# Softcapped attention and a two-layer MLP on one core: one MLP pass instead of two laid beside the attention

## The chip, the cores and the metric

One core of one Trainium2 chip. The metric is the device time of the whole program in microseconds (us). TensorE (PE) does the matmuls, VectorE (DVE), ScalarE (ACT) and GpSimd (POOL) the elementwise work, SyncE (SP) issues the transfers. Each engine runs its own queue in order and waits on semaphores, and the program writes every queue out by hand.

## The reference

```python
# q, k, v: (2, 12, 448, 64) float32; cap = 30
scores = cap * np.tanh(np.matmul(q, k.transpose(0, 1, 3, 2)) / 8.0 / cap)
attn = softmax(scores)                        # over the last axis
x = np.matmul(attn, v)                        # then (2 * 448, 768)
# first layer, w_in (768, 2048), w_out (2048, 768)
h = x @ w_in;  g = np.where(h > 0, h, np.exp(np.minimum(h, 0)) - 1);  x = g @ w_out
# second layer, weights of its own
h = x @ w_in2; g = np.maximum(0.01 * h, h);                           return g @ w_out2
```

Each of the 448 rows of a batch needs all 12 heads of its own batch before its first layer can begin, and nothing of the other batch.

## The kernel before

**Attention.** It runs in 48 slots k, two for each of the 24 heads: slot k is half a head, 2 tiles of 112 queries by 448 keys. A slot passes through a pipeline of steps s. `score(k)` on PE makes four matmuls of 448 columns in step k-1. In step k ACT takes the tanh of them (`tanh`, L330), and DVE finds the row maxima (`maxima`, L416). In step k+1 ACT takes two exps (`exp`, L340). In step k+2 PE transposes the slot in 8 small matmuls (`transposes`, L556), ACT copies the result out rounded (`p_high`, L349) and DVE writes the remainder (`p_low`, L423). Every second step, s odd, PE multiplies a finished head h by its values, 8 matmuls (`values`, L581 and L582), and one step later DVE adds the halves up (`take_o`, L440 and L442). The reciprocals of the row sums are spread over the partitions by 4 small PE matmuls (`spread_inv`, L568), and DVE multiplies by them (`scale_x`, L449). For heads 12 and up both stand in the odd steps s = 2h+7. POOL splits the inputs into a rounded part and a remainder (`split_qk`, `split_v`, `x_parts`).

**Waits that matter here.** `score(k)` waits for `tanh` of slot k-1, which empties the one pair of score banks. `values(h)` for h above 12 waits for `scale_x(h-1)` (`pe.wait_ge(x_scaled, h)`), because the products and the spread reciprocals of the second batch share one bank. In an odd step s, so, PE makes the transposes of slot s-2, the spread reciprocals of head (s-7)/2, and at the end `values` of head (s-5)/2, and this last one waits for the `scale_x` of that same step. DVE's order in the step is `maxima(s)`, then the MLP units after the first of the step before, `p_low(s-2)`, a reciprocal, `scale_x`, and the first unit of this step. ACT's order is `tanh(s)`, `exp(s-1)`, the units after the first of the step before, `p_high(s-2)`, and the first unit of this step.

**MLP.** It is cut into 128 units: 4 passes (one layer of one batch each) of 32 units (16 of the first product, `hidden`, and 16 of the second, `output`). A unit is 18 matmuls of 448 columns (6 blocks in 3 products, L587 to L589) with 384 KB of weights. Its weights go from SP's transfer (`load_w`) to ACT's rounded copy (`w_high`, L357) and POOL's remainder (`split_w`, L289), both of which work 3 units ahead. A `hidden` unit also costs ACT two instructions in the first layer (L365, L367; one, L369, in the second) and DVE three (L456 or L459, L461, L463). Three PSUM banks rotate over the tiles.

**How the two are laid together.** `units_at(s)` gives each of the steps 30 to 54 its share of the first `MIXED` units. In a step, the first unit stands before `score(s+1)` on PE, the second before `values`, the others after it. Five of the six blocks of units 0 and 1 are made early, in steps 24 to 29 (`EARLY`), so each of the two has only its last block, 3 matmuls, in the mixed steps. All other units follow after step 54, one after another. The weights of units 3 to 5 are asked for by SP in step 29, behind the `load_v` of that step. That `load_v` waits for POOL's split of an earlier head (`v_split`).

```python
pe.wait_ge(x_scaled, h)                 # values(h), h > 12
pe.wait_ge(tanh_done, k)                # score(k), k >= 3
sp.wait_ge(v_split, h - 1)              # load_v(h), ahead of load_w(3)
```

**Passes.** `layer_of` and `batch_of` give a pass its layer and batch. A pass of the first layer leaves its output in `x_hi` and `x_lo` of its batch, where the second layer reads it.

Of the kernel before, what the change touches and what calls it, by code (L numbers as in the profile page):

```python
# [12 lines left out]
BATCH, HEADS, SEQ, HD = 2, 12, 448, 64  # L13
# [8 lines left out]
FC = D_FF // P  # L22
# [3 lines left out]
PASS_UNITS = 2 * MAT_UNITS  # L26
# [14 lines left out]
EARLY = {24: ((0, (0, 1)),), 25: ((0, (2, 3)),), 26: ((1, (0, 1)),), 27: ((1, (2, 3)),), 28: ((0, (4,)),), 29: ((1, (4,)),)}  # L41
FIRST_STEP = 30
STEPS = 55
MIXED = 2 * PASS_UNITS

ONE_BANK = NHEAD // 2
MLP_BANKS = 3
# [3 lines left out]
def units_at(s):  # L51

    n = STEPS - FIRST_STEP
    lo = max(0, s - FIRST_STEP) * MIXED // n
    hi = max(0, s + 1 - FIRST_STEP) * MIXED // n
    us = list(range(lo, hi))
# [5 lines left out]


def layer_of(pas):
    return pas % 2


def batch_of(pas):
    return pas // 2


def dram_unit(u):

    return layer_of(u // PASS_UNITS) * PASS_UNITS + u % PASS_UNITS
# [10 lines left out]
def build(nc, qT, kT, v, w, cap, out):  # L85
    with ExitStack() as ctx:
# [6 lines left out]
        def sem(name):  # L93
            return ctx.enter_context(nc.semaphore(name))
# [46 lines left out]
        def tile_no(pas, i):  # L141
            return pas * PASS_TILES + i

        def tile_bank(pas, i):
            j = tile_no(pas, i) % MLP_BANKS
            return mlp_ps[:, j, 0:SEQ] if j < 2 else o_ps[:, 1, 0:SEQ]
# [18 lines left out]
        tile_read, y_hi_done = sem("tile_read"), sem("y_hi_done")  # L165
# [5 lines left out]
        def _(sp):  # L171
# [24 lines left out]
            def unit(u):  # L196
                pas, r = divmod(u, PASS_UNITS)
                load_w(u + AHEAD + RAW)
                if layer_of(pas) and r - MAT_UNITS in TILE_END:
                    t, batch = TILE_END[r - MAT_UNITS], batch_of(pas)  # L200
                    n = batch * KC + t
                    sp.wait_ge(tile_read, tile_no(pas, FC + t) + 1)
                    sp.dma_start(out[t, :, batch * SEQ:(batch + 1) * SEQ], y_out[:, n % Y_BUFS, :]
                                 ).then_inc(y_stored[n % Y_BUFS], 16)
# [28 lines left out]
            for us in units_at(STEPS - 1)[1:]:  # L233
                for u in us:
                    unit(u)
            for u in range(MIXED, UNITS):
                unit(u)
# [4 lines left out]
        def _(pool):  # L242
# [42 lines left out]
            def split_w(u):  # L285
                if u >= UNITS:
                    return
                pool.wait_ge(w_hi_done, u + 1)
                pool.tensor_tensor(w_lo[:, u % RING, :], w_raw[:, u % RAW, :], w_hi[:, u % RING, :].bitcast(F32),  # L289
                                   ALU.subtract).then_inc(w_split, 1)  # L290
# [25 lines left out]
            for us in units_at(STEPS - 1)[1:]:  # L316
                for u in us:
                    split_w(u + AHEAD)
            for u in range(MIXED, UNITS):
                split_w(u + AHEAD)  # L320

        @block.scalar
        def _(act):
# [35 lines left out]
            def hidden(pas, f):  # L359
                b, ps = f % 2, tile_bank(pas, f)  # L360
                act.wait_ge(unit_done, pas * PASS_UNITS + f + 1)
                if pas or f >= 2:
                    act.wait_ge(g_done, pas * FC + f - 1)
                if layer_of(pas) == 0:
                    nc.scalar.activation(act_g[:, b, :], ps, ACT.Relu, scale=-1.0).then_inc(relu_done, 1)  # L365
                    act.wait_ge(relu_done, batch_of(pas) * FC + f + 1)
                    nc.scalar.activation(act_g[:, b, :], act_g[:, b, :], ACT.Exp, scale=-1.0).then_inc(act_done, 1)  # L367
                else:
                    nc.scalar.activation(act_g[:, b, :], ps, ACT.Copy, scale=LEAK).then_inc(act_done, 1)  # L369

            def output(pas, t):
                act.wait_ge(unit_done, pas * PASS_UNITS + MAT_UNITS + ((t + 1) * FC - 1) // UB + 1)
                nc.scalar.activation(x_hi[:, KC * batch_of(pas) + t, :], tile_bank(pas, FC + t), ACT.Copy
                                     ).then_inc(y_hi_done, 1)

            def unit(u):
                pas, r = divmod(u, PASS_UNITS)
                if r < MAT_UNITS:
                    hidden(pas, r)
                elif r - MAT_UNITS in TILE_END and layer_of(pas) == 0:  # L380
                    output(pas, TILE_END[r - MAT_UNITS])
                if u + AHEAD < UNITS:
                    w_high(u + AHEAD)
# [19 lines left out]
            for us in units_at(STEPS - 1)[1:]:  # L403
                for u in us:
                    unit(u)
            for u in range(MIXED, UNITS):
                unit(u)

        @block.vector
        def _(dve):  # L410
# [66 lines left out]
            def unit(u):  # L477
                pas, r = divmod(u, PASS_UNITS)
                if r < MAT_UNITS:
                    hidden(pas, r)  # L480
                elif r - MAT_UNITS in TILE_END:
                    output(pas, TILE_END[r - MAT_UNITS])
# [36 lines left out]
            for us in units_at(STEPS - 1)[1:]:  # L519
                for u in us:  # L520
                    unit(u)
            for u in range(MIXED, UNITS):
                unit(u)

        @block.tensor
        def _(pe):
# [58 lines left out]
            def product(dst, r, c, hi, lo, start, stop):  # L585
                blk = slice(c * P, (c + 1) * P)
                nc.tensor.matmul(dst, w_hi[:, r, blk], hi, start=start, stop=False)  # L587
                nc.tensor.matmul(dst, w_hi[:, r, blk], lo, start=False, stop=False)  # L588
                return nc.tensor.matmul(dst, w_lo[:, r, blk], hi, start=False, stop=stop)  # L589

            def bank_free(pas, i):
                j = tile_no(pas, i)
                if j < 2:
                    pe.wait_ge(p_lo_done, ALONE_P)
                elif j == 2:
                    pe.wait_ge(x_scaled, ONE_BANK)
                else:
                    pe.wait_ge(tile_read, j - 2)

            def hidden(pas, f, chunks):  # L600
                u, base = pas * PASS_UNITS + f, KC * batch_of(pas)
                pe.wait_ge(w_split, u + 1)
                bank_free(pas, f)
                for c in chunks:
                    if f < 2 or pas == 0:
                        if layer_of(pas) == 0:
                            pe.wait_ge(x_lo_done, base + c + 1)
                        else:
                            pe.wait_ge(tile_read, tile_no(pas - 1, FC + c) + 1)
                    last = product(tile_bank(pas, f), u % RING, c, x_hi[:, base + c, :], x_lo[:, base + c, :], c == 0,  # L610
                                   c == KC - 1)
                if KC - 1 in chunks:
                    last.then_inc(unit_done, 1)
# [14 lines left out]
            def unit(u):  # L628
                pas, r = divmod(u, PASS_UNITS)
                if r < MAT_UNITS:  # L630
                    done = early_chunks(u)
                    hidden(pas, r, [c for c in range(KC) if c not in done])
                else:
                    output(pas, r - MAT_UNITS)
# [3 lines left out]
            for s in range(STEPS):  # L638
                before_scores, before_values, after_values = units_at(s)
                if 2 <= s <= SLOTS + 1:  # L640
                    transposes(s - 2)
                for h in range(NHEAD):
                    if s == inv_step(h):
                        spread_inv(h)
                for u in before_scores:
                    unit(u)
                if s + 1 < SLOTS:
                    score(s + 1)
                for u in before_values:
                    unit(u)  # L650
                if s % 2 == 1 and 0 <= (s - 5) // 2 < NHEAD:
                    values((s - 5) // 2)
                for u, chunks in EARLY.get(s, ()):
                    hidden(0, u, chunks)
                for u in after_values:
                    unit(u)
# [34 lines left out]
```

## Time and profile before

| | |
|---|---|
| median of 3 runs | 636.35 us (635.9 to 636.58) |
| the profiled execution | 635.71 us, of which the span is 633.7 us |
| PE busy | 608.3 us, 96% of the span |
| DVE, ACT, POOL busy | 294.4, 302.1, 364.6 us |
| mean granted PE clock | 0.997 of full |

The span runs from the first instruction to the last. All durations below are of the one profiled execution. Matmuls overlap in the pipeline, so one of 448 columns shows about 370 ns while the next starts some 205 ns after it. The cost of a group of them is read from start to start, not from its busy time. The steps 0 to 29 fill the first 113 us, the mixed steps 30 to 54 the stretch to about 370 us, and the rest is MLP alone.

### The profile page before, as it was taken

The numbers are of one execution on the slowest core, as the hardware profiler recorded it, in microseconds if no ns is written. First come the engines' busy times: TensorE is split into PE (matmuls) and PEld (weight loads), VectorE is DVE, ScalarE is ACT, GpSimd is POOL, SyncE is SP. The second block draws the span as 40 slices with busy tenths as digits, with TensorE's granted clock in tenths as the row PEclk, the third lists the DMA queues.
The fourth block names the chain that finished last, engine by engine and source line by source line (L and its number), as shares of the span: only waits on it lengthen the run. The fifth ranks groups of instructions, "written<-read, shape, count | busy, mean of one in ns | idle before, by whom it ended". The sixth has DMA issues, their size and how long they took to land.

```text
span 633.7 us, 8630 instructions
## 1 busy us (share of the span) xinstructions
PE 608.3 (96%) x3168; PEld 547.3 (86%) x3168; DVE 294.4 (46%) x561; ACT 302.1 (48%) x526; POOL 364.6 (58%) x323
## 2 busy tenths in 40 slices
PE   4888799999999999999999999999999999999998
PEld 3676688899999999999999999999999999999997
DVE  5899888876653324567561100455300025551000
ACT  5999887866654444555432221554422323332220
POOL 6778987675764764645447454445635444555450
PEclk9999999999999999999999999999999999999999
DMA  5353322543342423322324334233334233334420
GB/s 159 101 157 88 79 83 73 173 129 103 113 123 88 123 84 87 103 80 83 98 80 138 121 122 128 76 106 118 106 119 120 81 99 105 119 101 141 132 85 29
DMA packets 30329, 67.40 MB, mean 106 GB/s; under 512 B 3536, under 2 KB 13904, under 8 KB 30288
## 3 DMA queue, kind: packets, MB, share of 16 engines
q1 hardware_dynamic: 30288, 66.86, 35.1%
q8 instruction: 25, 0.41, 0.3%
q14 instruction: 16, 0.13, 0.1%
HBM read 64.09 MB, written 2.75 MB: 105 GB/s over the span
## 4 chain that ended last, share of the span: by engine, by line
PE 86%; DVE 6%; ACT 3%; issue 2%; POOL 1%; DMA 0%; SPq 0%; POOLq 0%; ACTq 0%
PE mlp_ps L587 17%; PE mlp_ps L588 17%; PE mlp_ps L589 17%; PE o_ps L587 8%; PE o_ps L588 8%; PE o_ps L589 8%; PE probs_t L556 3%; PE o_ps L581 2%; PE o_ps L582 2%; DVE p_lo L423 2%; DVE soft L416 2%; PE scores L542 2%; PE scores L543 1%; ACT soft L340 1%; ACT p_hi L349 1%
## 5 line engine op out<-in xcount | busy, mean ns | idle before, releaser
L289 POOL TENSOR_TENSOR w_lo<-w_raw,w_hi 128x768 fp32r<-128x768 f32 x128 | 235.5, 1846 | 212.3 <-ACT w_hi L357 212.2
L357 ACT ACTIVATE w_hi<-w_raw 128x768 fp32r<-128x768 f32 x128 | 106.1, 837 | 88.1 <-PE mlp_ps L589 60.9
L587 PE MATMUL mlp_ps<-x_hi,w_hi 128*128 128x448 f32 x258 | 95.5, 370 | 0.0
L589 PE MATMUL mlp_ps<-x_hi,w_lo 128*128 128x448 f32 x258 | 94.7, 367 | 0.0
L588 PE MATMUL mlp_ps<-x_lo,w_hi 128*128 128x448 f32 x258 | 94.7, 367 | 0.0
L587 PE MATMUL mlp_ps<-g_hi,w_hi 128*128 128x448 f32 x256 | 94.5, 369 | 0.0
L588 PE MATMUL mlp_ps<-g_lo,w_hi 128*128 128x448 f32 x256 | 94.1, 367 | 0.0
L589 PE MATMUL mlp_ps<-g_hi,w_lo 128*128 128x448 f32 x256 | 94.1, 367 | 0.0
L416 DVE TENSOR_SCALAR_CACHE_REDUCE soft<-soft,neg_abs 112x448 f32<-112x448 f32 x96 | 60.7, 669 | 15.4 <-ACT soft L330 15.2
L340 ACT ACTIVATE soft<-soft,neg_max 112x448 f32<-112x448 f32 x96 | 63.2, 664 | 6.0 <-DVE soft L416 6.0
L423 DVE TENSOR_TENSOR p_lo<-probs_t,p_hi 112x896 fp32r<-112x896 f32 x38 | 41.3, 1087 | 30.8 <-ACT p_hi L349 30.7
L330 ACT ACTIVATE soft<-scores 112x896 f32<-112x896 f32 x47 | 43.0, 915 | 22.1 <-PE scores L543 22.1
L587 PEld LDWEIGHTS mlp_ps<-x_hi,w_hi 128*128 128x128 f32 x258 | 48.5, 188 | 4.5
L589 PEld LDWEIGHTS mlp_ps<-x_hi,w_lo 128*128 128x128 f32 x258 | 48.4, 188 | 4.5
L588 PEld LDWEIGHTS mlp_ps<-x_lo,w_hi 128*128 128x128 f32 x258 | 48.5, 188 | 4.3
L587 PEld LDWEIGHTS mlp_ps<-g_hi,w_hi 128*128 128x128 f32 x256 | 48.1, 188 | 4.7
L589 PEld LDWEIGHTS mlp_ps<-g_hi,w_lo 128*128 128x128 f32 x256 | 48.1, 188 | 4.6
L588 PEld LDWEIGHTS mlp_ps<-g_lo,w_hi 128*128 128x128 f32 x256 | 48.1, 188 | 4.5
L542 PE MATMUL scores<-k_hi,q_stack 128*112 128x448 f32 x94 | 37.0, 394 | 11.4 <-DVE k_lo L488 6.0
L587 PE MATMUL o_ps<-g_hi,w_hi 128*128 128x448 f32 x128 | 47.3, 370 | 0.0
L588 PE MATMUL o_ps<-g_lo,w_hi 128*128 128x448 f32 x128 | 47.0, 367 | 0.0
L589 PE MATMUL o_ps<-g_hi,w_lo 128*128 128x448 f32 x128 | 47.0, 367 | 0.0
(80 smaller groups left out, 1035.4 us busy)
## 6 DMA issues: line engine op xcount, KB each, us to landing
w_raw<-w_units SPq DMA_DIRECT2D x128, 384.0 KB, 3.1
q_raw<-qT SPq DMA_DIRECT2D x24, 224.0 KB, 2.7
k_raw<-kT SPq DMA_DIRECT2D x24, 224.0 KB, 2.5
v_raw<-v_rows SPq DMA_DIRECT2D x24, 112.0 KB, 2.2
y_t<-y_out SPq DMA_DIRECT2D x12, 224.0 KB, 1.9
cap_col<-cap_value SPq DMA_DIRECT2D x1, 0.5 KB, 4.5
```

The costliest lines, as they stand in the source:

```text
L289: pool.tensor_tensor(w_lo[:, u % RING, :], w_raw[:, u % RAW, :], w_hi[:, u % RING, :].bitcast(F32), ALU.subtract).then_inc(w_split, 1)
L330: nc.scalar.activation(soft[0:QT, k % SOFT, :, :], scores_of(k)[0:QT, :, 0:SEQ], ACT.Tanh, scale=scale_reg).then_inc(tanh_done, 1)
L340: nc.scalar.activation(soft[0:QT, b, t, :], soft[0:QT, b, t, :], ACT.Exp, bias=neg_max[:, c, t:t + 1], scale=-1.0, accum_out=row_sum[:, h ...
L357: nc.scalar.activation(w_hi[:, u % RING, :], w_raw[:, u % RAW, :], ACT.Copy).then_inc(w_hi_done, 1)
L416: nc.vector.tensor_scalar(soft[0:QT, b, t, :], soft[0:QT, b, t, :], neg_abs[0:QT, 0:1], BIG, ALU.mult, ALU.min, accum_out=neg_max[:, c, t: ...
L423: nc.vector.tensor_tensor(p_lo[:, h % 2, :, cols].rearrange("p (a b) q -> p a b q", a=2), probs_of(k)[0:QT, :, 0:SEQ].rearrange("p a (b q) ...
L542: nc.tensor.matmul(dst[0:QT, t, 0:SEQ], q_stack[:, b, rows], k_hi[:, b, :], start=True, stop=False)
L556: last = nc.tensor.transpose(probs_of(k)[0:QT, c // 2, col:col + QT], soft[0:QT, k % SOFT, t, c * QT:(c + 1) * QT], ident[:, :])
L581: nc.tensor.matmul(o_bank, v_both[:, b, c, :], p_hi[:, b, c, :], start=(c == 0), stop=False)
L587: nc.tensor.matmul(dst, w_hi[:, r, blk], hi, start=start, stop=False)
L588: nc.tensor.matmul(dst, w_hi[:, r, blk], lo, start=False, stop=False)
L589: return nc.tensor.matmul(dst, w_lo[:, r, blk], hi, start=False, stop=stop)
```

## The change

The diff is whole. `MIXED` goes from two passes to one, so that the 25 mixed steps hold 32 units instead of 64: one each, and two in seven of them (steps 33, 37, 40, 44, 47, 51 and 54; none has three). The order of the passes becomes first layer of batch 0, first layer of batch 1, second layer of batch 0, second layer of batch 1. The wait of a second-layer pass for its input names the pass two before.

```diff
-MIXED = 2 * PASS_UNITS
+MIXED = PASS_UNITS
...
 def layer_of(pas):
+    return pas // 2
+
+
+def batch_of(pas):
     return pas % 2
-
-
-def batch_of(pas):
-    return pas // 2
...
                         if layer_of(pas) == 0:
                             pe.wait_ge(x_lo_done, base + c + 1)
                         else:
-                            pe.wait_ge(tile_read, tile_no(pas - 1, FC + c) + 1)
+                            pe.wait_ge(tile_read, tile_no(pas - BATCH, FC + c) + 1)
```

In step 30 only unit 0 is left, and in step 31 only unit 1 (before, step 30 held units 0 and 1, and step 31 units 2, 3 and 4).

## Rows read from the trace of the kernel before

**Rows 1.** The page: busy time, and the PE line of the 40 slices.

```profile
PE 608.3 (96%) x3168; PEld 547.3 (86%) x3168; DVE 294.4 (46%) x561; ACT 302.1 (48%) x526; POOL 364.6 (58%) x323
PE   4888799999999999999999999999999999999998
```

**Rows 2.** Busy time in windows: alone, mixed, MLP; then around one idle stretch.

```profile
22.00:68.00 46.00, 39.52 (x254) 32.84 (x252) 43.88 (x97) 43.41 (x89) 37.30 (x54) 1.00 0.39 112
...
113.00:370.00 257.00, 256.63 (x1361) 235.35 (x1361) 128.78 (x237) 126.19 (x219) 150.97 (x125) 1.00 0.36 108
370.00:633.70 263.70, 260.58 (x1262) 236.34 (x1260) 70.07 (x112) 81.48 (x121) 124.81 (x69) 1.00 0.34 105
...
77.90:81.30 3.40, 3.40 (x17) 3.15 (x16) 3.04 (x10) 2.06 (x5) 3.15 (x4) 0.50 0.40 116
```

**Rows 3.** Timeline of PE: start, duration, line, tiles; ends of counted matmul runs.

```profile
217.36 0.36 PE L587 MATMUL mlp_ps<-g_hi,w_hi 128*128 128x448 f32 x1
...
221.00 0.37 PE L581 MATMUL o_ps<-p_hi,v_both 112*128 112x448 f32 x1
...
392.34 0.37 PE L587 MATMUL o_ps<-x_hi,w_hi 128*128 128x448 f32 x1
...
511.38 0.37 PE L587 MATMUL mlp_ps<-x_hi,w_hi 128*128 128x448 f32 x1
```

**Rows 4.** Timeline of PE from step 30 on, 109 to 119 us.

```profile
109.84 0.95 PE L556 MATMUL probs_t<-ident,soft 112*112 112x112 f32 x8 [0.39 <-DVE p_lo L423]
...
113.02 0.95 PE L556 MATMUL probs_t<-ident,soft 112*112 112x112 f32 x8 [0.18 <-DVE p_lo L423]
114.32 0.57 PE L568 MATMUL o_ps<-ident,row_inv 112*128 112x112 f32 x4 [0.35 <-DVE x_raw L442]
114.66 0.45 PE L587 MATMUL o_ps<-x_hi,w_hi 128*128 128x448 f32 x1
118.39 0.37 PE L542 MATMUL scores<-k_hi,q_stack 128*112 128x448 f32 x1
```

**Rows 5.** Timeline of ACT from 111 us.

```profile
112.21 0.58 ACT L367 ACTIVATE act_g<-act_g 128x448 f32<-128x448 f32 x1
115.23 0.85 ACT L357 ACTIVATE w_hi<-w_raw 128x768 fp32r<-128x768 f32 x1 [2.44 <-DMA w_raw<-w_units]
115.98 0.90 ACT L330 ACTIVATE soft<-scores 112x896 f32<-112x896 f32 x1
116.78 0.66 ACT L340 ACTIVATE soft<-soft,neg_max 112x448 f32<-112x448 f32 x1
...
118.08 0.53 ACT L365 ACTIVATE act_g<-mlp_ps 128x448 f32<-128x448 f32 x1
...
128.57 0.54 ACT L365 ACTIVATE act_g<-mlp_ps 128x448 f32<-128x448 f32 x1 [2.15 <-PE mlp_ps L589]
...
130.37 0.91 ACT L349 ACTIVATE p_hi<-probs_t 112x896 fp32r<-112x896 f32 x1
```

**Rows 6.** Timeline of SP and POOL around 111 us.

```profile
110.49 0.74 POOL L267 TENSOR_TENSOR v_both<-v_raw,v_both 112x256 fp32r<-112x256 f32 x1
...
111.63 1.38 SPq L194 DMA_DIRECT2D w_raw<-w_units  x3
```

**Rows 7.** Timeline of DVE, 121 to 123 us: the end of an odd step.

```profile
121.12 1.08 DVE L423 TENSOR_TENSOR p_lo<-probs_t,p_hi 112x896 fp32r<-112x896 f32 x1
...
122.29 0.60 DVE L449 TENSOR_TENSOR x_raw<-x_raw,o_ps 64x448 f32<-64x448 f32 x1
```

**Rows 8.** Timeline of PE, 73 to 81 us: one idle stretch and what followed.

```profile
76.76 0.44 PE L581 MATMUL o_ps<-p_hi,v_both 112*128 112x448 f32 x1 [2.47 <-DVE x_raw L442]
...
78.92 1.69 PE L556 MATMUL probs_t<-ident,soft 112*112 112x112 f32 x8
```

## The prediction

> **What bounds the kernel now.** I read the page's busy times and its slices first, then windows over the three stages, the waits, and the timelines of the engines around the first mixed step. The page shows PE busy for 96% of the span and at nine tenths from the seventh slice on [rows 1]. The windows show why: attention alone (22 to 68 us) keeps PE busy for 39.5 of 46 us, with DVE and ACT at 43.9 and 43.4 of them, so there the elementwise chain sets the pace. In the mixed stretch PE is busy for 256.6 of 257 us, with ACT and DVE at about half, and in the MLP stretch for 260.6 of 263.7, of which the last 3 us are the tail [rows 2]. From 113 us on the kernel is nothing but PE work laid end to end. No matmul is added or removed by the change. It can therefore gain only where PE idles after 113 us, and the idle rows there are 0.18 and 0.35 us [rows 4]. The seams between passes cost nothing now either: the seam into the fourth pass at 511.38 us lies exactly 32 units of 3.72 us behind the start of the third at 392.34 [rows 3]. So the reordered passes, whose inputs are then ready longer ahead, save 0. The question is what PE loses when the 25 mixed steps have half the filler.
>
> **Does the thinner stage still cover attention?** On average, yes. From start to start PE spends on a step of attention 0.70 to 0.77 us for the transposes, 0.32 for the spread reciprocals (odd), 0.81 for scores, 1.64 for values (odd); a unit is 3.64 [rows 3] to 3.73 (114.66 to 118.39 us) [rows 4]. A head (two steps) with 2.56 units is 5.07 + 9.5 = 14.5 us of PE. ACT needs for it about 2 x (0.80 + 1.30 + 0.80) for tanh, exps and p_high, and 1.80 for each hidden unit with its w_high (128.57 to 130.37) [rows 5], together 10.4 us. So no engine becomes the bound; single waits do.
>
> **Step 31, the large term.** Steps 30 and 31 hold only the last blocks of units 0 and 1, 3 matmuls (0.7 us) each, where before step 31 had three whole units, 11 us. What lies under those 11 us now comes to light.
> First, unit 1's 0.7 us ran in step 30 ahead of transposes which waited in any case for p_lo, and starts now in step 31, after the spread reciprocals at 114.32 (which wait for DVE as before). Loss 0.7 us, and PE has finished unit 1 at 114.66 + 0.7 = 115.4.
> Second, score(32) waits for tanh(31). ACT stands from 112.7 to 115.23 before w_high(3), whose weights SP asked for at 111.63, after POOL's split at 110.49 + 0.74 had released the load_v ahead of it in SP's queue [rows 5, 6]. Nothing of that is changed. So tanh(31) runs from 115.98 to 116.88 and score(32) starts at 116.95 instead of 115.4, 1.5 us late. Before, unit 2 (114.66 to 118.39) covered it [rows 4].
> Third, values(13) waits for scale_x(12). Behind tanh(31), ACT makes exp(30), 116.78 to 118.08 [rows 5], and p_high(29), to 119.0; DVE then makes p_low(29), 1.08, and a reciprocal, and its scale_x(12) begins 1.17 after p_low and takes 0.60 [rows 7]: 119.0 + 1.17 + 0.60 = 120.8. PE is done with score(32) at 117.8, so it idles for 3.1 us. Before, units 3 and 4 were there.
> Fourth, the clock. Early in this trace PE idled 2.47 us for the same kind of wait, and 1.1 us after it had resumed, the granted clock fell to 0.50 (1.2 GHz) for 3.4 us [rows 2, 8]; 8 transposes then took 1.49 us from start to start instead of 0.75. Idle stretches of 1.5 and 3.1 us with 0.8 us of work between should do the same. 3.4 us of PE work at half speed loses 1.7 us. If it stays up, 0; if it stays down twice as long, 3.4; I take the row.
> Behind values(13) nothing waits: p_low(29) is done at 120.1 and exp(30) at 118.1, before transposes(30) at 122.5, and from there every step has a full unit.
> Sum of step 31: 0.7 + 1.5 + 3.1 + 1.7 = 7.0 us.
>
> **The other odd steps.** In an odd step with one unit PE reaches values 0.77 + 0.32 + 3.79 + 0.81 = 5.7 us after the start of the transposes. ACT's chain begins with the hidden unit of the even step before, whose matmuls end 0.8 us before that start (0.2 us later in its own timeline): -0.6 + 1.80 (hidden and w_high) + 0.80 (tanh) + 1.30 (exps) + 0.90 (p_high) + 1.17 + 0.60 (DVE) = 6.0 us. So values waits 0.3 us. That holds where both steps have one unit and the even one's is a hidden unit: steps 35, 39 and 43, together 0.9 us. Where either has a second unit there are 3.7 us to spare, and from step 45 on the output units put no relu and exp in the chain, so it ends a microsecond earlier. Bounds: 0, and 1 us in each of these three and in 41, 45 and 49, 6. I take 0.9. The other waits clear by more: score(s+1) comes 2.1 us after its tanh, transposes in an odd step 1.9 us after p_low, the reciprocals 1.4 us after take_o.
>
> **The last steps and the queues.** x_parts(11) on POOL is free after scale_x(23) in step 53; PE has units 29, 30 and 31 and five of unit 32's six blocks, 14 us, before it reads it. SP's load of weights u+6 is released by w_lo(u+3), now with 2 more steps to spare. The outputs of batch 0 leave in the third pass, in the pattern in which batch 1's leave now in the fourth. All three cost 0.
>
> **The pitch of the matmuls.** The rows show two spacings at the same clock: 18 matmuls take 3.64 us in the unit at 217.36 and 3.72 in all of the 32 units from 392.34 to 511.38, that is 202.5 and 206.7 ns [rows 3]. Of the 64 mixed units 34 go at the short one and 30 at the long one; from 370 us on all go at the long one. Which one a run gets is settled when it follows other PE work, and it keeps it until interrupted. I see no rule for it. With the same share, 17 of the 32 units left in the mix are short, so 17 x 0.072 = 1.2 us is lost. Ends: all 32 short, 0.1; none, 2.4; and below zero if the long run of 98 units should come out short, 98 x 0.072 = 7.1 us less than in the sum.
> The Trainium skill, "TensorE: Matmul & The Clock Gate", section "Back-to-back issue gap", gives N / 2.4 + 2.5 ns between isolated matmuls, an estimate of 189 ns for 448 columns, with no dependence on neighbours; by it this term is 0 and the sum 1.2 us lower. Neither spacing of this trace agrees with it.
>
> **Sum.** 7.0 + 0.9 + 1.2 = 9.1 us on the profiled execution's 635.71, 644.8. That execution lies 0.64 below the median of the runs, so 645.4 us.
>
> **The rivals.**
> (a) PE is kept full as now. For it: ACT and DVE are at half load in the mix [rows 2], and 14.5 us of PE stand against 10.4 of ACT. Against it: step 31 has hardly a unit, and the two waits there are dated by rows. Time: 636.35 + 0.7 + 1.2 = 638.2, or 636.9 if unit 1's matmuls hide.
> (b) The chain tanh, exp, p_high, p_low, scale_x sets the pace of all thin odd steps, not of three. The Trainium skill, "Perfetto Trace Analysis", section "Optimization Strategy", advises to interleave regimes with different busiest engines; less is interleaved here, and that speaks against the change. In this trace: the alone stage runs with PE idle for 6.5 of 46 us [rows 2]. At the 6 us bound of above, 645.4 + 5.1 = 650.5. Against it: a full unit in each step gives the chain 3.7 us which that stage lacks.
> (c) The long run takes the short spacing, stalls as forecast: 645.4 - 7.1 = 638.3. For it: the runs of 54 matmuls from 338 us on keep it from end to end. Against it: the last thing before the long run is a set of spread reciprocals straight after a unit, and the two such places now, at 349 and 370 us, were both followed by the long spacing.
> (d) Faster than before, the same mechanism with a price from the point where it outweighs the stalls: if the short spacing holds in the 98 units and step 31 costs only its first two terms, 2.2 us, the sum is 2.2 + 0.9 + 1.2 - 7.1 = -2.8, 633.5 us. It decides once all stalls together stay under 5.9 us.
>
> **Chances.** Forecast, 641.5 to 648.5, 0.62. (a) 0.10, half of it within the 0.2%. (b) 0.11. (c) 0.12. (d) 0.05. What a measurement of this kernel can tell from no change is about 0.2%, 1.3 us. Faster 0.05, same 0.07, slower 0.88. The range takes in most of (c) and the lower part of (b): 638.0 to 649.5.
>
> **What would show it.** In the trace after: PE idle of about 1.5 us before L542 near 117 us, released by ACT L330, and of about 3 us before L581 near 121 us, released by DVE L449; a granted clock of 0.50 for a few us from about 119 to 122 us; idle of about 0.3 us before three more L581. The mixed stretch should end near 260 us and the MLP run after it be 98 units of 3.72 us. If L581 near 121 us doesn't wait, or the long run has a spacing of 203 ns, the forecast is wrong, and by which term is then plain.

## The result, and the profile after

The changed kernel takes 640.38 us (639.83 to 641.72, 4 runs) against 636.12 us before (634.77 to 636.58, 4 runs); the ratio is 1.0068, 95% interval 1.0052 to 1.0084. So it is slower by 4.3 us where 9 were forecast. The profiled execution took 641.72 us, its span is 639.9. Of that 1.3 us are not the change's: in the stretch before step 30, which is the same in both kernels, the clock stood at half for 6.8 us instead of 3.4. Transposes(29), at 113.02 us before [rows 4], start at 114.28. In three of the experiments one execution took 854 to 2246 us, and the medians below leave it out.

Step 31 went as forecast, but for how long the clock stood at half. The timeline of PE from there (start, duration, line, tiles, idle time before and its releaser):

```profile
114.28 0.95 PE L556 MATMUL probs_t<-ident,soft 112*112 112x112 f32 x8 [0.78 <-DVE p_lo L423]
115.59 0.57 PE L568 MATMUL o_ps<-ident,row_inv 112*128 112x112 f32 x4 [0.35 <-DVE x_raw L442]
115.93 0.45 PE L587 MATMUL mlp_ps<-x_hi,w_hi 128*128 128x448 f32 x1
118.14 0.43 PE L542 MATMUL scores<-k_hi,q_stack 128*112 128x448 f32 x1 [1.36 <-ACT soft L330]
...
121.95 0.71 PE L581 MATMUL o_ps<-p_hi,v_both 112*128 112x448 f32 x1 [2.77 <-DVE x_raw L449]
...
125.07 1.70 PE L556 MATMUL probs_t<-ident,soft 112*112 112x112 f32 x8
126.45 0.72 PE L587 MATMUL o_ps<-x_hi,w_hi 128*128 128x448 f32 x1
```

Unit 1 lies bare behind L568 (without it in step 30, L556 at 114.28 waits 0.78 us, where it waited 0.18 before), L542 waits for tanh(31), and L581 for scale_x(12) (L449). L556 at 125.07 takes 1.38 us from start to start instead of 0.70. ACT shows why the tanh is late, as in [rows 5]:

```profile
113.48 0.58 ACT L367 ACTIVATE act_g<-act_g 128x448 f32<-128x448 f32 x1
116.34 0.84 ACT L357 ACTIVATE w_hi<-w_raw 128x768 fp32r<-128x768 f32 x1 [2.29 <-DMA w_raw<-w_units]
117.09 0.90 ACT L330 ACTIVATE soft<-scores 112x896 f32<-112x896 f32 x1
```

The windows (stretch, length, busy time of PE, PEld, DVE, ACT and POOL, then the granted clock, DMA share and GB/s) show the clock at half twice, once on each side of step 30:

```profile
76.50:83.30 6.80, 6.23 (x23) 5.65 (x24) 5.11 (x13) 3.50 (x7) 6.07 (x8) 0.50 0.27 70
...
120.80:127.70 6.90, 5.75 (x19) 5.24 (x20) 3.99 (x10) 4.07 (x8) 1.83 (x1) 0.51 0.38 119
```

What the forecast did not have is in the long MLP run. These rows answer the last two of [rows 3], each the first matmul of a unit, units 64 and 96:

```profile
403.13 0.36 PE L587 MATMUL o_ps<-x_hi,w_hi 128*128 128x448 f32 x1
...
519.87 0.36 PE L587 MATMUL mlp_ps<-x_hi,w_hi 128*128 128x448 f32 x1
```

32 units in 116.74 us are 3.648 us each, 202.7 ns a matmul. Before they were 3.72 us, 206.7 ns a matmul [rows 3]. Below, the two are called 203 and 207 ns. One window over 100 us of each kernel says the same; the count in brackets behind the busy time of PE is the number of its instructions. Before:

```profile
400.00:500.00 100.00, 100.00 (x485) 90.83 (x484) 30.66 (x49) 40.01 (x62) 51.46 (x29) 1.00 0.37 109
```

After:

```profile
400.00:500.00 100.00, 100.00 (x495) 92.69 (x494) 32.54 (x52) 30.95 (x45) 51.70 (x29) 1.00 0.40 122
```

Both are full of matmuls at the full clock, and the second holds ten more.

### The profile page after: what moved, and what is told of

It is laid out like the page before. It is cut to its first block, busy times and chain, and to the rows that moved or that the text cites. A ratio compares the mean times of both kernels' runs of the same rounds, so it can differ in the third digit from the quotient of the medians.

```text
span 639.9 us, 8630 instructions
## 1 busy us (share of the span) xinstructions
PE 609.4 (95%) x3168; PEld 552.6 (86%) x3168; DVE 295.2 (46%) x561; ACT 302.7 (47%) x526; POOL 364.8 (57%) x323
## 4 chain that ended last, share of the span: by engine, by line
PE 83%; DVE 6%; POOL 4%; ACT 3%; issue 2%; DMA 1%; SPq 0%; POOLq 0%; ACTq 0%; DVEq 0%
PE mlp_ps L587 16%; PE mlp_ps L588 16%; PE mlp_ps L589 16%; PE o_ps L587 8%; PE o_ps L588 8%; PE o_ps L589 8%; PE probs_t L556 3%; PE o_ps L581 3%; PE o_ps L582 2%; DVE p_lo L423 2%; DVE soft L416 2%; PE scores L542 1%; PE scores L543 1%; POOL w_lo L289 1%; ACT soft L340 1%
## 5 line engine op out<-in xcount | busy, mean ns | idle before, releaser
L587 PE MATMUL mlp_ps<-x_hi,w_hi 128*128 128x448 f32 x258 | 95.0, 368 | 0.0
L587 PE MATMUL mlp_ps<-g_hi,w_hi 128*128 128x448 f32 x256 | 93.9, 367 | 0.0
L587 PEld LDWEIGHTS mlp_ps<-x_hi,w_hi 128*128 128x128 f32 x258 | 48.5, 188 | 3.9
L587 PEld LDWEIGHTS mlp_ps<-g_hi,w_hi 128*128 128x128 f32 x256 | 48.1, 188 | 3.7
L542 PE MATMUL scores<-k_hi,q_stack 128*112 128x448 f32 x94 | 38.2, 407 | 12.2 <-ACT soft L330 5.8
L581 PE MATMUL o_ps<-p_hi,v_both 112*128 112x448 f32 x96 | 37.9, 394 | 11.8 <-DVE x_raw L442 6.5
L587 PE MATMUL o_ps<-g_hi,w_hi 128*128 128x448 f32 x128 | 47.1, 368 | 0.0
```

The source lines that it names most:

```text
L542: nc.tensor.matmul(dst[0:QT, t, 0:SEQ], q_stack[:, b, rows], k_hi[:, b, :], start=True, stop=False)
L581: nc.tensor.matmul(o_bank, v_both[:, b, c, :], p_hi[:, b, c, :], start=(c == 0), stop=False)
```

## The experiments

Each ran beside the kernel before on the same chip; ratios are to it. Its median there was 636.00 to 636.35 us (636.12 beside the changed kernel), so a comparison with the changed kernel's 640.38 us carries a few tenths. A comparison that leaves out the early clock is the stretch of the profiled executions from the spread reciprocals of step 31 (115.59 us in the changed kernel) to the first matmul of unit 30 (279.09): 163.5 us in the changed kernel. Code that an experiment adds moves its line numbers by one to three: L582 with a releaser L450, say, is the changed kernel's L581 with L449.

**The order of passes alone.** The kernel before with one pass in the mix:

```diff
-MIXED = 2 * PASS_UNITS
+MIXED = PASS_UNITS
```

> The kernel before with MIXED at one pass and nothing else: 32 units in the mix, passes in the old order. Theory (all of the loss lies in the thinned mixed steps, the order of passes is free): the same stalls as in the changed kernel, 1.5 us before L542 and 3.0 us before L581 in step 31, 1.0 us before L581 in steps 35, 39 and 43, the clock at half for some us behind step 31; time as the changed kernel, 640.4, if the long MLP run takes the 203 ns spacing, and 647.5 (98 units x 0.072 us more) if it takes 207. Rival (the new order of passes costs or saves by itself): the mixed stage as in the changed kernel up to 260 us but waits of PE at the seams of passes in the long run, or none there and another time by more than 2 us at the same spacing.

640.16 us, ratio 1.0049 (1.0030 to 1.0068). PE's waits behind 100 us (engine and line, releaser: us in total, times, longest):

```profile
PE o_ps L581 <- DVE x_raw L449: 4.5, 4, 2.0
PE scores L542 <- ACT soft L330: 2.0, 1, 2.0
```

They are at the places of the changed kernel's waits and as long together, 6.5 us against 6.6, but in step 31 they are 2.0 and 2.0 instead of 1.4 and 2.8: here the clock fell at 116.0 us, during the first of them, and stood at half for 10.2 us instead of 6.8. The stretch to unit 30 takes 164.3 us. The long run is at 203 ns here too, and has no idle time at any seam. So the new order of passes costs and saves nothing that these runs can tell, and the difference lies in the thinned mix and in the spacing. The units from 64 on stand behind the same PE instructions in number, with the same weights and tiles, as in the kernel before, and have the other spacing: it doesn't belong to a unit or to its place in the queue.

**A unit moved under the wait of step 31.** The changed kernel with the units of each step from 30 on written out. The changed kernel gives step 31 one unit and step 33 two; here it is the other way round:

```diff
+COUNTS = [1, 2, 1, 1, 1, 1, 1, 2, 1, 1, 2, 1, 1, 1, 2, 1, 1, 2, 1, 1, 1, 2, 1, 1, 2]
...
+    us = list(range(lo, lo + COUNTS[s - FIRST_STEP]))
```

> The changed kernel with one unit moved from step 33 to step 31, where it stands between scores and values. Theory (the values of step 31 wait for scale_x, and the half clock follows from that idle time): the 2.8 us wait of L581 near 121 us goes, the clock stays full there (2.7 us), and step 33, now with one unit, gets a wait of about 1 us of its own: 3.0 + 2.7 - 1.0 = 4.7 us less than the changed kernel up to the end of the mix, 635.7 if the long run keeps the 203 ns spacing, 642.7 if it falls to 207. Rival (the loss is the thinner mix as a whole): the idle time turns up in other steps, and the mix ends less than 2 us earlier.

637.08 us, ratio 1.0009 (0.9998 to 1.0020), the spacing of the long run 203 ns.

```profile
PE o_ps L582 <- DVE x_raw L450: 3.4, 4, 1.0
...
PE scores L543 <- ACT soft L331: 1.2, 1, 1.2
```

The 2.8 us wait is gone, no L582 waits over 1.0, and the granted clock stays full in the profiled execution. The stretch to unit 30 takes 158.7 us, 4.8 less than in the changed kernel, where 4.7 were expected. By the medians it is 3.3 us: in the changed kernel the profiled execution was the slowest of four, and with a mean granted clock of 0.989 against 0.992 in the others it had the half clock for longest.

**The units dealt to the odd steps.**

```diff
+COUNTS = [2, 2, 1, 2, 1, 2, 1, 2, 1, 2, 1, 1, 1, 1, 1, 1, 1, 1, 1, 1, 1, 2, 1, 1, 1]
```

> The changed kernel with its 32 units dealt out anew: two each in steps 30, 31, 33, 35, 37, 39 and one in each other step but 51, which has two. Theory: values waits nowhere but perhaps in steps 41 and 43 (outputs begin with unit 16 in step 40), so PE idles only for the tanh in step 31, under 1.5 us in all, and the clock stays full: 10.9 - 1.5 = about 9 us less than the changed kernel up to the end of the mix, so 631.5 if the long run has the 203 ns spacing (4.6 below the kernel before) and 638.5 if it has 207. Rival (ACT with two units in every odd step falls behind): waits of over 1 us before the transposes L556 or the scores L542 of the even steps, and a mix that ends less than 4 us earlier.

632.78 us, ratio 0.9944 (0.9927 to 0.9961). What is left of PE's waits behind 100 us:

```profile
PE o_ps L582 <- DVE x_raw L450: 1.8, 2, 1.0
PE probs_t L557 <- DVE p_lo L424: 1.0, 3, 0.4
PE o_ps L569 <- DVE x_raw L443: 0.4, 1, 0.4
```

The two L582 are those of steps 41 and 43; L543 doesn't wait at all. The same 32 units under the same attention cost 7.6 us less by the medians, 8.3 in the stretch to unit 30, by their places alone. 9 were expected, with at most 1.5 us for all waits; those in 41 and 43 cost about 1.9, by which the version below without them is faster.

**One matmul more ahead of the long run.** The kernel before, with a matmul into an idle bank whose result isn't used:

```diff
+            for _ in range(1):
+                nc.tensor.matmul(scores[0:QT, 0, 0:SEQ], q_stack[:, 1, 0:QT], k_hi[:, 1, :], start=True, stop=True)
             for u in range(MIXED, UNITS):
                 unit(u)
```

> The kernel before with one matmul of 448 columns more, into the idle scores bank, ahead of the first unit after step 54; its result isn't used. Theory (the spacing of a long run is settled by the phase at which it starts and kept): the added matmul may throw the run of 64 units from 207 to 203 ns; if it does, it stays there to the end and the time falls by 64 x 0.072 = 4.6 us to 631.5; if it doesn't, the time is that of before plus 0.2. Rival (the spacing belongs to the addresses or to the order of the passes): it stays at 207 ns whatever stands ahead, 636.3. Second rival (the chip changes between the spacings within a run): part of the 64 units at each.

632.71 us, ratio 0.9937 (0.9917 to 0.9956): more work, and 3.6 us less time, where 4.6 were expected.

```profile
400.00:500.00 100.00, 100.00 (x496) 92.68 (x495) 31.62 (x51) 40.13 (x62) 53.07 (x29) 1.00 0.37 111
```

All units from 64 on are at 203 ns. Tiles, order and the work of the other engines are the kernel before's, so none of these alone sets the spacing.

The units ahead of the added matmul, whose code is the same in both kernels, are not all as they were: behind its first matmuls, unit 7 goes at 203 ns in the kernel before (from 138.35 us) and at 207 here (from 139.62), and eight of the units 6 to 14 differ in this way. Of the 62 whole mixed units 32 are at 203 ns there and 28 here. One and the same code can get either spacing; from unit 15 to 63 the two executions agree.

**The same matmul in the changed kernel**, ahead of unit 32:

```diff
+            for _ in range(1):
+                nc.tensor.matmul(scores[0:QT, 0, 0:SEQ], ...)
```

> The changed kernel with the same added matmul ahead of the first unit after step 54, whose result isn't used. Theory (every interruption of a run of matmuls draws its spacing anew, by the phase): the run of 96 units may fall from 203 to 207 ns; if so it stays there and the time is 640.4 + 0.2 + 96 x 0.072 = 647.5, which is what the change costs with the spacing that the kernel before has; if it stays at 203, 640.6. Rival (the added matmul always leads to 203 ns): 640.6 for certain. Second rival (a thin mix leads to 203 ns, by order or addresses): 640.6 as well.

646.89 us, ratio 1.0139 (1.0080 to 1.0199). Here it goes the other way:

```profile
400.00:500.00 100.00, 100.00 (x486) 90.83 (x485) 32.54 (x52) 30.10 (x44) 51.00 (x28) 1.00 0.39 118
```

Units 28 to 31 are at 203 ns and all from unit 32 on at 207. Three runs lie between 646.74 and 647.47, the fourth at 640.55, 6.2 to 6.9 lower, which is the price of the other spacing. It wasn't profiled, so that it had that spacing is a reading of its time alone. It would be the exception: by their times all 58 executions of the kernel before beside the experiments (634.64 to 637.58 us) had the long spacing in the long run, as its profile has.

**The same matmul in the middle of the long run** of the kernel before:

```diff
             for u in range(MIXED, UNITS):
+                if u == 96:
+                    nc.tensor.matmul(scores[0:QT, 0, 0:SEQ], ...)
                 unit(u)
```

> The kernel before with the added matmul ahead of unit 96, in the middle of the long run at 207 ns. Theory (the spacing is kept until the run is interrupted and drawn anew there): units 64 to 95 at 207 ns, and from unit 96 on all units at one spacing, 207 or 203; at 203 the time falls by 32 x 0.072 = 2.3 us to 634.2. Rival (it is settled once, where PE work turns from attention to MLP): 207 to the end, 636.5.

634.04 us, ratio 0.9968 (0.9956 to 0.9979). The first window lies ahead of the added matmul at 513.01 us, the second behind it:

```profile
400.00:500.00 100.00, 100.00 (x486) 90.83 (x485) 31.66 (x51) 40.11 (x62) 51.66 (x29) 1.00 0.35 106
530.00:630.00 100.00, 100.00 (x494) 92.42 (x493) 26.18 (x42) 26.28 (x37) 47.30 (x26) 1.00 0.33 102
```

The spacing turns at the interruption, as the theory allowed (634.2 us) and the rival didn't.

**row_den earlier on POOL.** The changed kernel from step 30 on:

```diff
-                if s % 2 == 1 and 0 <= (s - 3) // 2 < NHEAD:
+                if s % 2 == 1 and 0 <= (s - 3) // 2 < NHEAD and s < FIRST_STEP:
                     denominators((s - 3) // 2)
...
+                if s % 2 == 0 and s + 1 > FIRST_STEP and 0 <= (s - 2) // 2 < NHEAD:
+                    denominators((s - 2) // 2)
                 for u in units_at(s)[0]:
                     split_w(u + AHEAD)
```

> The changed kernel with POOL's row_den (L274) from step 30 on made one step earlier, behind split_qk and ahead of the weights of the even step. Theory (in steps 35, 39 and 43 the reciprocal waits 0.5 us for row_den, which stands behind 5 us of POOL's splits; the forecast left POOL's queue out): the waits of L581 in these steps shrink by 0.5 us each, to the 0.3 us that the forecast had, 1.5 us in all, 638.9. Rival (ACT's and DVE's own chain is that late): the reciprocal starts as early but the waits stay at 0.8 us, 640.4. Step 31 is the same by both.

639.60 us, ratio 1.0046 (1.0031 to 1.0061). First the changed kernel's waits from 143 to 215 us, steps 35 to 43:

```profile
PE o_ps L581 <- DVE x_raw L449: 2.5, 3, 0.8
```

and the experiment's:

```profile
PE o_ps L583 <- DVE x_raw L451: 0.7, 3, 0.2
```

1.8 us less, 0.6 each, and the stretch to unit 30 is 1.8 us shorter too, where 1.5 were expected. By the medians it is 0.8, less than the runs can tell apart: the intervals of the two ratios overlap.

**The weights ahead of load_v on SP.**

```diff
-                if s % 2 == 1 and 2 <= s // 2 + 1 < NHEAD:
-                    load_v(s // 2 + 1)
                 if s == FIRST_STEP - 1:
                     for u in range(RAW, AHEAD + RAW):
                         load_w(u)
+                if s % 2 == 1 and 2 <= s // 2 + 1 < NHEAD:
+                    load_v(s // 2 + 1)
```

> The changed kernel with SP's three weight transfers of step 29 asked for ahead of the load_v of that step instead of behind it. Theory (step 31 is late by ACT's wait of 2.3 us for w_raw, which sits behind load_v in SP's queue): ACT's wait goes, tanh(31) and all behind it come 2.3 us earlier, L542 doesn't wait (1.4 less), L581 waits under 2 us instead of 2.8. If the clock still falls, 2.3 us less, 638.1; if it doesn't, 2.7 more, 635.4. Rival (the transfer is late by itself, or DVE binds): L581 near 121 us waits as long as now, 640.4.

638.28 us, ratio 1.0032 (1.0018 to 1.0045). ACT's wait is gone, L542 follows at once, and L581 still waits nearly as long:

```profile
114.84 0.45 PE L587 MATMUL mlp_ps<-x_hi,w_hi 128*128 128x448 f32 x1
115.53 0.37 PE L542 MATMUL scores<-k_hi,q_stack 128*112 128x448 f32 x1
...
119.13 0.45 PE L581 MATMUL o_ps<-p_hi,v_both 112*128 112x448 f32 x1 [2.63 <-DVE x_raw L449]
```

DVE shows the new limit of step 31:

```profile
115.58 0.62 DVE L463 TENSOR_TENSOR g_lo<-mlp_ps,g_hi 128x448 fp32r<-128x448 f32 x1
116.12 0.67 DVE L416 TENSOR_SCALAR_CACHE_REDUCE soft<-soft,neg_abs 112x448 f32<-112x448 f32 x1
...
117.32 1.09 DVE L423 TENSOR_TENSOR p_lo<-probs_t,p_hi 112x896 fp32r<-112x896 f32 x1
```

With the tanh early, DVE's unit 0 and the maxima behind it end at 117.3 and hold p_low up, with no idle time between them. L581 starts 4.29 us behind L587, where the changed kernel has 6.02: 1.7 us gained of the 2.3. In this execution the clock stayed full behind step 31, though PE idled for 2.6 us, and the stretch to unit 30 is 4.3 us shorter: those 1.7 and the 2.7 of the clock. It took 636.45 us, the median 638.28. The other nine had a mean granted clock of 0.991 to 0.996 against its 0.997, so in most the clock was at half for longer; where, no trace shows.

**All three repairs together.**

```diff
# the edits of the three experiments above: COUNTS of the odd steps, early row_den, early weights
```

> The changed kernel with all three repairs: two units in each odd step from 31 to 39 and in step 30, row_den one step earlier on POOL, the weights of step 29 ahead of load_v on SP. Theory: behind the first two transposes PE waits at most in steps 41 and 43, 1.0 us less in all than with the new dealing alone (632.8), so 631.8 at 203 ns in the long run, 4.4 below the kernel before; 638.7 at 207 ns. Rival (the waits of the odd steps come from ACT's and DVE's chain alone): as the new dealing alone, 632.8.

630.86 us (630.49 to 631.14), ratio 0.9918 (0.9904 to 0.9932), faster than both kernels; 631.8 was expected. PE's waits behind 100 us are 1.4 us in all, the kernel before's own:

```profile
PE probs_t L559 <- DVE p_lo L426: 1.0, 3, 0.4
PE o_ps L571 <- DVE x_raw L445: 0.4, 1, 0.4
```

So the waits in 41 and 43 are gone, against the rival. This version is not faster than the kernel before by having less in the mix. 116 of its 126 whole units are at the short spacing and 32 of the kernel before's: 84 x 0.072 = 6.0 us, about the 5.5 between them. With its one added matmul the kernel before has 92, and 24 x 0.072 = 1.7 us is about the 1.85 that are left.

**Two and three added matmuls** ahead of unit 64 in the kernel before, `range(2)` and `range(3)`.

> The kernel before with two added matmuls ahead of unit 64 instead of one. Theory (the spacing of the long run is drawn by the phase at its start): either spacing may come, and stays to the end: 632.9 at 203 ns, 636.7 at 207 ns. Rival (a run at 207 that is interrupted goes to 203, one at 203 goes to 207): 203 ns as with one, 632.9.

> The kernel before with three added matmuls ahead of unit 64. By the theory of the phase again 633.1 or 636.9, and not necessarily as with two; by the rival (each interruption turns the spacing over) 203 ns, 633.1.

636.04 us, ratio 0.9999 (0.9989 to 1.0009), and 635.99, ratio 1.0007 (0.9994 to 1.0020): 207 ns in both. With two:

```profile
400.00:500.00 100.00, 100.00 (x486) 90.83 (x485) 30.67 (x49) 39.95 (x62) 51.38 (x29) 1.00 0.36 110
```

One added matmul turns the run, two and three don't, so it isn't the interruption as such, and the rival that each interruption turns it is out.

## Why the prediction was wrong

The sign and the place of the stalls were right, the size was not: +9.1 forecast, +4.3 in the medians. 640.38 us lies below the forecast of 641.5 to 648.5, and inside the wider 638.0 to 649.5 only because that takes in rival (c). One term was 7.1 us too high and two others together 3.1 too low, so it is partly luck that the total missed by no more than 4.8.

**The pitch, the step that failed.** The prediction took the long run, 98 units, at 3.72 us each or 207 ns a matmul, as before, and gave 0.12 to its rival (c). (c) came about: 98 units x (3.648 - 3.720) = -7.1 us. Its argument was that spread reciprocals straight after a unit had twice been followed by the long spacing. In the changed kernel the same L568, at 275.05 us and straight after a unit, is followed by the short one. Why the run took the short one there stays open. Two cases were no rule, and the text had said that it saw none; a forecast with two outcomes 7 us apart should have given the second far more than 0.12. With the long spacing the changed kernel costs what the added matmul showed, 646.9 us; the sum had 645.4. The formula that the prediction quotes is for isolated matmuls, and this run is a stream of them; its single value, 189 ns, could not choose between two spacings.

**Step 31: right, but for the clock.** From start to start: unit 1 bare, 0.7 (0.7 forecast); L542 late, 115.93 + 0.69 to 118.14, 1.5 (1.5); L581 late, 118.14 + 0.82 to 121.95, 3.0 (3.1). The clock stood at half for 6.8 us instead of 3.4: from L581 to the end of unit 2 it cost 1.5 on the values, 0.7 on the transposes and 0.6 on the unit, 2.7 before rounding (1.7 forecast, with a bound of 3.4). In the profiled execution of the experiment that covers the wait the clock stayed full. The clock fell at this place in four of the five profiled executions that have the wait of L581, and in none of those without it. So the idle time is the likely cause, but not a sure one: in the fifth, with the early weights, PE idled 2.6 us and the clock stayed full.

**The other odd steps: 3.0 us, 0.9 forecast.** They are the steps named, 35, 39 and 43, and no others. Each costs 1.0 us instead of 0.3, within the bounds. The sum followed ACT and DVE and left out a queue that the prediction's own steps pass, POOL's. In step 35:

```profile
148.17 0.57 POOL L248 TENSOR_SCALAR k_hi<-k_raw 128x448 fp32r<-128x448 f32 x1 [1.48 <-PE scores L543]
...
151.45 1.86 POOL L289 TENSOR_TENSOR w_lo<-w_raw,w_hi 128x768 fp32r<-128x768 f32 x1
153.39 0.20 POOL L274 TENSOR_SCALAR row_den<-row_sum 112x4 f32<-112x4 f32 x1
```

and on DVE:

```profile
152.05 1.09 DVE L423 TENSOR_TENSOR p_lo<-probs_t,p_hi 112x896 fp32r<-112x896 f32 x1 [0.50 <-ACT p_hi L349]
153.62 0.18 DVE L433 RECIPROCAL row_inv<-row_den 112x4 f32<-112x4 f32 x1 [0.48 <-POOL row_den L274]
153.72 0.60 DVE L449 TENSOR_TENSOR x_raw<-x_raw,o_ps 64x448 f32<-64x448 f32 x1
```

The splits of the next head wait for the scores at the end of the even step, take 3.3 us, a weight split follows, and the denominators come last. The reciprocal of another head, which stands ahead of scale_x on DVE, waits for them. Taking row_den out from behind them left waits of about 0.2 us, the forecast's 0.3.

**The seams, the queues of SP, the last steps: right.** With the order alone undone the time is the same within the measurement, and the changed kernel's trace has no wait of PE behind step 43. Their cost was 0 as far as these show.

**The pitch in the mix: right in size.** Of units 2 to 29, 19 are at 203 ns. Before, it is 32 of the 62 whole mixed units (the prediction has 34 of 64), so 13 fewer, 13 x 0.072 = 0.9 us. What is left of the profiled difference of 6.2 us, after 1.3 for the early clock, 7.9 for step 31, 3.0 for the odd steps and -7.1, is 1.1; 1.2 was forecast.

**The other rivals.** (a) fell by the waits in the trace. (b) fell because the odd steps with a second unit near them have no wait. (d) fell with step 31, whose third and fourth term came. Redealing the units removed them, and with the short spacing kept, 632.8 us came out, near the 633.5 of (d): its threshold, that the short spacing decides once all stalls stay under 5.9 us, holds there.

## What to carry to other kernels

A full engine hides the waits of others: before filler is taken away, date each wait that it covers, step by step, with every queue that feeds it, here POOL's as well as ACT's and DVE's. Where filler is scarce its place can make up for its amount: 32 units cost 7.6 us less in the odd steps than spread evenly, and with the other two repairs PE waits no longer than with 64. When two kernels whose PE is full differ by a per cent, compare the start-to-start spacing of their matmuls before looking for a cause in the edit.

## What the runs showed of the hardware

**Two spacings at one clock.** Matmuls of 448 columns, each with its own weights, follow each other at 206.7 or at 202.7 ns on average, both at a granted clock of 1.00, and in the long runs of every trace here, behind the first few matmuls, one spacing holds from one interruption to the next, over up to 99 units (1782 matmuls, from 275.37 us in the changed kernel). An interruption may turn it in either direction (207 to 203 at unit 64 and at unit 96 of the kernel before, 203 to 207 at unit 32 of the changed one) or not (two or three matmuls instead of one). Units 6 to 14 of the kernel before came out differently in different executions of the same code. That the phase at which a run starts decides fits all of this but isn't shown; what the phase is against is open. The short spacing isn't an even one: its start-to-start steps in the trace go from 199 to 207 ns, those of the long one are 206 and 207.

**The half clock.** Around the early idle stretch of 2.5 us, in code that all kernels share, the clock was at half for 3.4 us in some profiled executions (before), for 6.8 in others (after), and never in those of the old order and of the unit moved under step 31. Unit 1 starts at 113.65 us in the old order and at 115.93 in the changed kernel: that is 2.3 us between single executions. Behind step 31 it was at half for 6.8 us in the changed kernel and 10.2 in the old order, and not with the early weights, although PE had just idled 2.63 us.
